# Moving the sum-of-squares accumulator of an attention and MoE kernel from PSUM to SBUF

**Profiler page.** The page is one execution under the profiler, slowest core; times in us unless marked ns, Lnnn a source line. Parts: engine busy times, 40 slices in busy tenths (PEclk is TensorE's granted clock), DMA queues, the critical chain, the costliest instruction groups (busy, mean ns, idle before and its releaser), DMA issues.

```text
span 1096.7 us, 13572 instructions
## 1 busy us (share of the span) xinstructions
PE 1085.8 (99%) x4912; PEld 912.4 (83%) x4912; DVE 638.3 (58%) x938; ACT 578.6 (53%) x878; POOL 53.2 (5%) x28
## 2 busy tenths in 40 slices
PE   8999999999999999999999999999999999999997
PEld 7878888888888888888888888888888888889897
DVE  5855665556556555555555665655655655555554
ACT  6765655545555454554554554554545555455543
POOL 3350510000000000000000000000000000000000
PEclk9999999999999999999999999999999999999999
DMA  9913000000000000000000000000000000000000
GB/s 349 294 77 96 1 1 20 20 0 19 19 0 19 6 14 8 11 19 0 19 19 0 19 19 0 19 19 0 19 19 0 14 0 19 1 1 20 1 17 18
DMA packets 59350, 33.33 MB, mean 30 GB/s; under 512 B 50368, under 2 KB 54976, under 8 KB 59072
## 3 DMA queue, kind: packets, MB, share of 16 engines
q1 hardware_dynamic: 59328, 33.04, 10.7%
HBM read 26.87 MB, written 6.16 MB: 30 GB/s over the span
## 4 chain that ended last, share of the span: by engine, by line
PE 98%; DMA 1%; DVE 0%; ACT 0%; SPq 0%; DVEq 0%; issue 0%
PE y_acc L472 16%; PE hid L452 16%; PE hid L456 16%; PE y_acc L466 16%; PE hid L454 16%; PE y_acc L468 16%; PE y_acc L415 3%; PE fold_acc L441 1%; DMA qk<-k_dram 1%; SPq L297 0%; ACT w_in_hi L571 0%; DVEq L117 0%; DVE y L730 0%; SPq L298 0%; DVE neg_max L734 0%
## 5 line engine op out<-in xcount | busy, mean ns | idle before, releaser
L789 DVE TENSOR_TENSOR gated_lo<-gated,gated_hi 128x512 fp32r<-128x512 f32 (+1 forms) x384 | 265.9, 692 | 268.7 <-ACT gated_hi L630 268.7
L630 ACT ACTIVATE gated_hi<-gated 128x512 fp32r<-128x512 f32 (+1 forms) x384 | 239.3, 623 | 291.9 <-DVE gated L781 147.0
L472 PE MATMUL y_acc<-gated_lo,w_out_hi 128*128 128x512 f32 (+1 forms) x768 | 295.4, 385 | 0.0
L468 PE MATMUL y_acc<-gated_hi,w_out_hi 128*128 128x512 f32 (+1 forms) x768 | 295.3, 385 | 0.0
L466 PE MATMUL y_acc<-gated_hi,w_out_lo 128*128 128x512 f32 (+1 forms) x768 | 295.2, 384 | 0.0
L625 ACT ACTIVATE ramp<-hid,zero 128x512 f32<-128x512 f32 (+1 forms) x192 | 130.7, 681 | 103.7 <-PE hid L456 101.5
L625 ACT ACTIVATE ramp<-hid,half 128x512 f32<-128x512 f32 (+1 forms) x192 | 130.4, 679 | 97.1 <-PE hid L456 94.7
L784 DVE SCALAR_TENSOR_TENSOR gated<-ramp,hid 128x512 f32<-128x512 f32 (+1 forms) x192 | 129.8, 676 | 87.8 <-ACT ramp L625 86.6
L781 DVE TENSOR_TENSOR gated<-ramp,hid 128x512 f32<-128x512 f32 (+1 forms) x192 | 130.0, 677 | 77.0 <-ACT ramp L625 75.7
L472 PEld LDWEIGHTS y_acc<-gated_lo,w_out_hi 128*128 128x128 f32 x768 | 144.2, 188 | 27.8 <-DVE gated_lo L789 0.3
L466 PEld LDWEIGHTS y_acc<-gated_hi,w_out_lo 128*128 128x128 f32 x768 | 144.2, 188 | 27.4
(11 more groups left out here) (83 smaller groups left out, 588.6 us busy)
## 6 DMA issues: line engine op xcount, KB each, us to landing
v_raw<-v_dram SPq DMA_DIRECT2D x44, 128.0 KB, 3.0
out_dram<-out_sb SPq DMA_DIRECT2D x44, 128.0 KB, 2.4
qk<-q_dram SPq DMA_DIRECT2D x10, 512.0 KB, 11.3
qk<-k_dram SPq DMA_DIRECT2D x10, 512.0 KB, 12.8
raw_a<-w_in_dram SPq DMA_DIRECT2D x4, 512.0 KB, 5.9
raw_b<-w_out_dram SPq DMA_DIRECT2D x1, 2048.0 KB, 14.7
raw_b<-w_in_dram SPq DMA_DIRECT2D x1, 2048.0 KB, 7.7
raw_a<-w_out_dram SPq DMA_DIRECT2D x1, 2048.0 KB, 9.1
```

Source lines behind the costliest of these rows:

```text
L468: nc.tensor.matmul(acc[:, m, 0:n], w_hi[:, f, cols], gated_hi[:, r, 0:n], start=False, stop=False)
L472: mm = nc.tensor.matmul(acc[:, m, 0:n], w_hi[:, f, cols], gated_lo[:, r, 0:n], start=False, stop=(f == NF - 1))
L630: nc.scalar.activation(gated_hi[:, f % GATE_RING, 0:n], gated[:, f % 2, 0:n], ACT.Copy) \
L789: nc.vector.tensor_tensor(gated_lo[:, f % GATE_RING, 0:n], gated[:, f % 2, 0:n], gated_hi[:, f % GATE_RING, 0:n].bitcast(F32), ALU.subtrac ...
```

**Timings so far.**

| | before |
|---|---|
| median of 3 runs | 1097.37 us (1096.88 to 1098.5) |
| profiled execution: its own time, and its span | 1098.5 us, 1096.7 us |
| PE busy | 1085.8 us, 99% |
| PEld busy | 912.4 us, 83% |
| DVE busy | 638.3 us, 58% |
| ACT busy | 578.6 us, 53% |
| POOL busy | 53.2 us, 5% |
| granted TensorE clock, mean | 0.997 |
| share of PE in the chain that ended last | 98% |

**Task.**

```python
def _attn_ref(q, k, v, tau):
    qn = q / (np.linalg.norm(q, axis=1, keepdims=True) + 1e-06)   # norm over the tokens
    kn = k / (np.linalg.norm(k, axis=1, keepdims=True) + 1e-06)
    s = kn.transpose(0, 2, 1) @ qn / tau                          # 256 x 256
    s = s - s.max(-1, keepdims=True)
    a = np.exp(s)
    a /= a.sum(-1, keepdims=True) + 1e-09
    return v @ a

def _moe_ref(x, w_in, w_out):
    h = x @ w_in
    return (h * np.clip(h + 3.0, 0.0, 6.0) / 6.0) @ w_out

def _moe2_ref(x, w_in, w_out):
    h = np.maximum(x @ w_in, 0.0)
    return (h * h) @ w_out
# output: _moe2_ref(_moe_ref(_attn_ref(...)))
```

**Modification.** The accumulator `sq_sum` becomes a tensor of its own in SBUF, 4 KB in each partition, placed between `sq` and `qk`, so that `qk` lies 4 KB further. It is cleared by GpSimd, behind the constants, and no longer by VectorE. The last step, from two partial sums to `norm_sq`, is one addition of the two halves and no longer a reduction over a strided view.

```diff
             sq = early_sb("sq", [P, SQ_RING, 2, 2, C], F32)
+            sq_sum = early_sb("sq_sum", [P, 2, 2, C], F32)
             qk = early_sb("qk", [P, QK_SLOTS, 2, QK_TILES, C], F32)
...
-        sq_sum = hid[:, :, :].rearrange("p x (n c) -> p x n c", c=C)
...
             nc.gpsimd.affine_select(out=ident[:, :], in_=ident[:, :], compare_op=ALU.not_equal, fill=1.0,
                                     base=0, pattern=[[-1, P]], channel_multiplier=1).then_inc(consts_ready, 1)
 
+            nc.gpsimd.memset(sq_sum[:, :, :, :], 0.0).then_inc(sum_zeroed, 1)
...
             dve.sem_inc(out_turned, CREDIT)
-            nc.vector.memset(hid[:, :, :], 0.0).then_inc(sum_zeroed, 1)
             for s, (c, j, n) in enumerate(squares):
...
             dve.wait_ge(summed, len(squares))
-            nc.vector.tensor_reduce(norm_sq[:, :].rearrange("p (x c) -> p x c", c=C),
-                                    sq_sum.rearrange("p x n c -> p x c n"), AX_X, ALU.add).then_inc(summed, 1)
+            nc.vector.tensor_tensor(norm_sq[:, :].rearrange("p (x c) -> p x c", c=C), sq_sum[:, :, 0, :],
+                                    sq_sum[:, :, 1, :], ALU.add).then_inc(summed, 1)
```

**Effect.** Run time went up by 1.1%.

The kernel with the change takes 1109.39 us (median of 4 runs, 1108.57 to 1110.26) against 1097.59 us before (median of 4 runs, 1096.88 to 1098.5); the ratio is 1.0108, 95% interval 1.0094 to 1.0122. It is slower by 11.8 us. The profiled executions span 1107.8 and 1096.7 us, 11.1 us apart; that is less than 11.8 because the profiled execution of the kernel before, with its own time of 1098.5 us, lay 0.9 us above the median. Names in the rows are those of buffers: GpSimd's output `qk_lo` lies in `w_fold_lo`, and TensorE's scores and sums lie in two buffers that both read `y_acc`.

A forecast was written before the change was run, and what follows sets the result against it. It took TensorE to run score matmuls without a gap until about 50 us and to bound the rest from 54 us, so delay stays. 1097.4 + 9.1 + 2 = 1108.5; predicted 1108.0 us, range 1103 to 1112.

The forecast's parts named there:

- an operation of the later MoE part: VectorE's L789 in the trace before: 1.03 instead of 0.69 us, starting 0.48 us before a GpSimd subtraction ends.
- a mere halving: Other case: VectorE runs at half speed under GpSimd instead of stopping; about 1102 us, no separate chance given.
- the time would not move: Rival: VectorE loses little mid-operation, 1.1 us slack plus 0.5 cover it; 1097.4 us, within 0.2% given 0.07.
- the ring: Ring of three squares between ScalarE and VectorE: VectorE's stop stops ScalarE, delaying GpSimd's next operand; norm_sq near 54.0 us.
- The slack: Before the change, norm_sq is finished at 43.84, about 1.1 us before TensorE's weight load that reads it (44.9).
- the wait: TensorE at the norm sums: norm_sq ready near 54.0 instead of the load at 44.9, a loss of 9.1 us.
- The clock: TensorE after idling for norm_sq: its clock falls, estimated to cost 2 us.
- another stretch: TensorE from 12 to 15 us, where its clock was 0.65 after a wait of 1.95.
- the sum of 1108.5: Forecast total for the kernel: 1097.4 before, plus 9.1 TensorE loss, plus 2 for the clock.

**Why the prediction was right.**

**The main cause, shown.** With the accumulator in SBUF, every addition of squares reads two SBUF operands, and such an addition stands still while GpSimd runs an operation that reads SBUF. GpSimd has three subtractions of 4.5 to 5.2 us in this part; each stretches one addition, from 1.23 to 4.66, 5.23 and 5.26 us, 11.5 us together. The matmuls that need the finished sum began 8.6 us later for it, and they and the ones behind them took 2.5 us more at a lower clock. With the accumulator put back in PSUM and the rest of the change kept, the kernel took 1097.72 us (ratio to the kernel before 1.0002); with the accumulator in SBUF and GpSimd's subtractions replaced by memsets, which leaves out the low parts of three pieces, it took 1097.40 (0.9996); with the subtractions halved it took 1101.71 (1.0035), and the stretched additions lost 5.0 us instead of 11.5. The change as it is took 1109.39 (1.0108). It is the second operand in SBUF that counts, and not the result written there: in the kernel before, a VectorE operation with one operand in SBUF, one in PSUM and its result in SBUF took 0.69 us inside a GpSimd subtraction, as it does elsewhere.

**That VectorE is stopped, and not slowed.** The prediction read this from only half a microsecond of overlap: an operation of the later MoE part, 1.03 instead of 0.69 us where it started 0.48 us before the end of a GpSimd subtraction. Half speed over those 0.48 us would have cost at most 0.24 us and not 0.34, so the row spoke against its case of a mere halving (1102 us). It could not speak of the middle of a long operation, where the prediction left a chance of 0.07 that the time would not move. The runs settle that:

| operation of VectorE | from its start to GpSimd's recorded end | lost |
|---|---|---|
| additions of squares, the change | 3.57, 4.15, 4.18 us | 3.43, 4.01, 4.04 us |
| the same, GpSimd's subtractions halved | 1.41, 1.99, 2.01 us | 1.26, 1.85, 1.87 us |
| the operation in the MoE part, kernel before | 0.48 us | 0.34 us |

The loss is the overlap less some 0.14 us, however long the overlap; a VectorE that was only slowed would lose a share of it. The Trainium skill, "SBUF — State Buffer", section "SBUF: two separate sides", says that a VectorE operation with two SBUF inputs and a GpSimd operation that reads SBUF need the same ports, and that the one that starts first has them for the whole instruction while the other is blocked. The traces agree but for the 0.14 us. They agree also that it takes a GpSimd operation that reads: beside a memset, with an overlap of 0.8 us, an addition took 1.23 us.

**The step by step timing.** The prediction followed the ring: VectorE stops, ScalarE runs three squares ahead and stops too, so that it makes the next operand for GpSimd later. It put the third subtraction at 36 to 40.6 us and norm_sq at 54.0. Measured were 35.17 to 40.33, and 53.66. The subtraction began 0.8 us early and took 5.16 instead of 4.6 us: that GpSimd is held back too, by an addition in flight, was not in the prediction, and the two differences nearly cancel. The move of norm_sq from 43.84 to 53.66, 9.8 us, adds up: the three groups of additions became 11.3 us longer (5.03, 5.03 and 12.84 to 8.44, 9.01 and 16.79), less 0.5 for the shorter last step (1.22 to 0.69), 0.7 of idle time between the groups that was used up (twice 0.56 to 0.23), and 0.3 because the first of these groups began that much earlier in this execution (18.24 against 18.57).

**The slack and the wait.** It expected TensorE to lose 9.1 us, from the weight load of the kernel before (44.9) to norm_sq (54.0). The matmuls on norm_sq began at 53.72 instead of 45.13 us, 8.6 us later: 0.3 of the difference is norm_sq, the rest that it counted from the weight load and not from the matmul. Counted from the same start of the additions it would be 8.9. The gain of 0.5 us in the last step and the memset taken off VectorE are worth nothing by themselves: with the accumulator in SBUF and memsets in the place of the subtractions norm_sq was ready at 43.25 instead of 43.84 us, and the kernel took 1097.40 us, the same as before within the interval.

**The clock.** It was estimated at 2 us from another stretch. Measured: the granted clock was 0.50 from 52 to 58 us behind a wait of 4.71 us, that is 1.2 GHz, and the matmuls up to the end of the scores took 7.0 instead of 4.5 us. With 20 matmuls that nothing uses put in front of the wait, the clock stayed at 1.00 (2.4 GHz), the same matmuls took 4.6 us, and the kernel took 1106.68 us, 2.7 us less than the change. So the term is 2.5 us, 0.5 more than the estimate, and the wait is 0.5 less. That the two misses cancel is luck, and 8.6 + 2.5 = 11.1 us is the difference of the spans. The predicted 1108.0 is 1.4 us below the measured median, the sum of 1108.5 0.9 us below. That the clock would fall at all was not certain: in the run with the subtractions halved it stayed at 1.00 behind a wait of 3.19 us.

**What the prediction left out.** TensorE also waits for the split pieces of the scores, 2.64 us in front of the second (31.1 us), and it runs at the low clock for 3.6 us behind it (0.50 from 31.5 to 34.5 us). This costs nothing at the end: it had its score matmuls done by 49.0 us, with norm_sq still 4.7 us away.

**What to carry to other kernels.**

Before moving an accumulator from PSUM to SBUF, look at what GpSimd does meanwhile: in these traces a VectorE operation with both tensor operands in SBUF and a GpSimd operation that reads SBUF did not overlap but for 0.14 us, so their times add, while with one operand in PSUM they ran side by side. An operation that is already in the trace with that pairing shows it, even if only half a microsecond overlaps: compare its duration where GpSimd runs and where it does not. A stopped operation is recorded as busy, so the busy time of VectorE (638.3 to 648.5 us here) hides a wait: ask for the longest one of a group, not for the mean.

**What the runs showed of the hardware.**

- A stopped operation of VectorE lost 0.13 to 0.15 us less than its overlap with GpSimd's record, in all seven cases measured here, with overlaps from 0.48 to 4.18 us. Whether it is let go a little before GpSimd's recorded end, or does a little of its work first, the records do not tell.
- GpSimd is held back in its turn: its operations that start during an addition took 5.12 and 5.16 us, and the one that found VectorE idle 4.54. With half the length it was 2.96 and 2.98 against 2.37 us.
- A wait of TensorE of 3.19 us left the granted clock at 1.00 from 48 to 56 us, one of 2.64 us in the trace of the change was followed by half clock until 34.7 us, and one of 4.71 us by 0.50. The length of the wait alone does not settle it. What else does stays open.
- A float32 matmul of 128x128 by 128x128 shows as two records of 0.11 us: 36 of them took 8.2 us.
